# Weight units in 2 KB rows, the copy of y ahead of the unit's sums, and x loads ahead of y stores

## The diff under test

The units lie in DRAM as seven rows of 2 KB to a partition, in places of their own, instead of one run of 14 KB. VectorE copies the pair's first y before it makes the unit's sums, and so before the low parts. GpSimd issues both x loads ahead of the pair's y stores, the first of the next pair's among them.

```diff
-    w_units = nc.dram_tensor("w_units", (NU, P, 2 * 7 * 2 * P), F32, kind="Internal").ap()
+    w_units = nc.dram_tensor("w_units", (NU, 7, P, 2 * 2 * P), F32, kind="Internal").ap()
...
+        def in_pieces(part):
+
+            return part[:, :, :, :, :].rearrange("p a b c n -> p (a b c n)").bitcast(F32).rearrange("p (k m) -> p k m", k=7)
...
-                sp.dma_start(slot[slot_of(s)][:, :, :, :, :].rearrange("p a b c n -> p (a b c n)").bitcast(F32),
-                             w_units[UNITS[s], :, :]).then_inc(slot_loaded[slot_of(s)], 16)
+                sp.dma_start(in_pieces(slot[slot_of(s)]), w_units[UNITS[s], :, :, :].rearrange("k p m -> p k m")).then_inc(slot_loaded[slot_of(s)], 16)
...
-            def load_pair(i):
-                for par in range(2):
-
-                    pool.wait_ge(x_turned, 2 * i + par + 1)
-                    load_x(row_of(2 * i + 2 + par), par)
-
-            for par in range(2):
-                store_y(par, par, par * P, par == 0)
-            for i in range(1, SURE):
-                load_pair(i)
+            def load_next(j):
+
+                pool.wait_ge(x_turned, j - 1)
+                load_x(row_of(j), j % 2)
+
+            store_y(0, 0, 0, True)
+            load_next(4)
+            store_y(1, 1, P)
+            for i in range(1, SURE - 1):
+                load_next(2 * i + 3)
...
                 for t in range(3 * (i - 1), min(3 * i, NT)):
                     scatter_marks(t)
+                load_next(2 * i + 4)
                 store_pair(i)
...
-                act.dma_start(w_units[bass.ds(3 * p + n, 1), :, :].rearrange("a p f -> p (a f)"),
-                                  slot[n % 2][:, :, :, :, :].rearrange("p a b c n -> p (a b c n)").bitcast(F32)
-                                  ).then_inc(w_stored, 16)
+                act.dma_start(w_units[bass.ds(3 * p + n, 1), :, :, :].rearrange("a k p m -> p (a k) m"),
+                                  in_pieces(slot[n % 2])).then_inc(w_stored, 16)
...
+                    if n is None and i == 1:
+                        dense_order()
+                    keep_y(i, 0, 7)
                     if n is not None:
                         unit_lo(p, n)
                         if n < 2:
                             split_mo(2 * p + n)
-                    elif i == 1:
-                        dense_order()
-                    keep_y(i, 0, 7)
                     keep_y(i, 1, 0)
```

More of the change, by code:

```diff
@@ L633, in rest @@
             def rest(i):
-                with pool.If(nt > 2 * i):
-                    load_pair(i)
+                if i + 1 < TMAX // 2:
+                    with pool.If(nt > 2 * i + 2):
+                        load_next(2 * i + 3)
+                        load_next(2 * i + 4)
+                        store_pair(i)
+                        rest(i + 1)
+                    with pool.If(nt < 2 * i + 3):
+                        store_pair(i)
+                else:
                     store_pair(i)
-                    if i + 1 < TMAX // 2:
-                        rest(i + 1)
-            rest(SURE)
+            rest(SURE - 1)
             loaded = pool.value_load(n_tiles[0:1, 3:4], min_val=32, max_val=16 * (TMAX // 2 + 1))
             stored = pool.value_load(n_tiles[0:1, 2:3], min_val=32, max_val=16 * TMAX)
-            pool.wait_ge(x_loaded[1], loaded)
+            pool.wait_ge(x_loaded[0], loaded)
             pool.wait_ge(y_stored, stored)
```

## The program it belongs to

```python
x = attention(q, k, v)                       # 4 x 8 heads x 768 x 64 -> 3072 x 512
e_idx = np.argmax(x @ w_gate + modality_bias[modality_id], axis=1)
for e in range(8):
    h = np.maximum(x[e_idx == e] @ w1[e], 0.0)              # 512 -> 1024
    out[e_idx == e] = gate_w[e_idx == e, None] * (h @ w2[e])
h = np.maximum(np.maximum(out @ m_w1, out @ m_w2), out @ m_w3)   # 512 -> 768
result = h @ m_wout
```

## Baseline

| what | value |
|---|---|
| median of 3 runs | 924.25 us (924.23 to 924.34) |
| profiled execution | 923.85 us, span 921.8 us, granted clock 0.991 |
| TensorE busy | 888.7 us, 96% |
| VectorE, ScalarE, GpSimd busy | 54%, 38%, 15% |
| DMA queues q8 and q14, kind "instruction" | 37 packets of 0.61 MB in all, 61 of 0.50 MB |
| store of a unit, issue to landing (9) | 6.4 to 9.1 us, median 7.3 |
| load of a unit (19) | median 7.5 us |
| y store, x load | median 4.6 us, 3.0 us |
| chain of waits, from 382.27 us | copy of y 0.69, y store 7.55 (from 383.63), x load 3.02 (from 393.09) |
| granted clock from 396 to 402 us | 0.72 (1.00 in the stretches around) |

### One profiled run, no edit

One profiled execution on the slowest core, in us unless ns is written; L12 is line 12 of the kernel. 1 busy time (PEld: TensorE's weight loads), 2 busy tenths in 40 slices (PEclk: granted clock), 3 DMA queues, 4 the chain that ended last, 5 costly groups with the idle time before them and its releaser, 6 DMA issues.

```text
span 921.8 us, 15295 instructions
## 1 busy us (share of the span) xinstructions
PE 888.7 (96%) x5008; PEld 722.3 (78%) x5008; DVE 494.2 (54%) x1349; ACT 352.9 (38%) x823; POOL 137.5 (15%) x234
## 2 busy tenths in 40 slices
PE   8999999989999999999999969999999999999996
PEld 6787778764888878878888858887888887888875
DVE  7778787857543436644442764456525546245530
ACT  6777777753222224422221532223322214222221
POOL 4112222232122222021000100000200001100012
PEclk9999999999999999999999979999999999999999
DMA  4534444276514445745332225441324502155201
GB/s 148 180 112 134 156 134 157 99 245 245 197 46 149 148 151 182 262 152 177 130 128 79 84 105 204 162 160 44 116 103 170 226 4 92 46 189 210 80 35 60
DMA packets 38802, 126.79 MB, mean 138 GB/s; under 512 B 5504, under 2 KB 12464, under 8 KB 35120
## 3 DMA queue, kind: packets, MB, share of 16 engines
q1 hardware_dynamic: 22944, 76.60, 24.0%
q0 software_dynamic: 8992, 26.80, 8.4%
q10 hardware_dynamic: 6768, 22.29, 6.7%
HBM read 87.63 MB, written 38.04 MB: 136 GB/s over the span
## 4 chain that ended last, share of the span: by engine, by line
PE 56%; DVE 3%; ACT 1%; DMA 1%; issue 1%; POOL 0%; DVEq 0%; POOLq 0%; ACTq 0%
PE bank L909 9%; PE bank L911 9%; PE bank L910 9%; PE bank L758 9%; PE bank L760 8%; PE bank L759 8%; PE bank L787 1%; DMA y_dense<-y 1%; PE bank L872 1%; PE bank L753 1%; DVE w_lo L1680 1%; ACT t_hi L1280 0%; DVE t_lo L1853 0%; DMA xr<-x_sorted 0%; DVE t_raw L1847 0%
## 5 line engine op out<-in xcount | busy, mean ns | idle before, releaser
L1313 ACT ACTIVATE snap<-bank 128x512 f32<-128x512 f32 x81 | 48.4, 598 | 194.4 <-PE bank L911 194.4
L909 PE MATMUL bank<-t_hi,slot 128*128 128x512 f32 x216 | 84.7, 392 | 0.0
L910 PE MATMUL bank<-t_lo,slot 128*128 128x512 f32 x216 | 84.5, 391 | 0.0
L911 PE MATMUL bank<-t_hi,slot 128*128 128x512 f32 x216 | 84.5, 391 | 0.0
L758 PE MATMUL bank<-w_hi,hT_hi 128*128 128x512 f32 x192 | 77.3, 402 | 2.6 <-DVE w_lo L1680 2.6
L758 PE MATMUL bank<-w_hi,xT_hi 128*128 128x512 f32 x192 | 76.5, 399 | 2.9 <-DVE xT_lo L1706 2.9
L760 PE MATMUL bank<-w_hi,hT_lo 128*128 128x512 f32 x192 | 76.3, 397 | 0.0
L759 PE MATMUL bank<-w_lo,hT_hi 128*128 128x512 f32 x192 | 75.9, 396 | 0.0
L1435 DVE CUSTOM_DVE_ANT_0 masked<-bank,masks 128x264 f32<-128x264 f32 (+1 forms) x192 | 67.2, 404 | 15.8 <-PE bank L672 15.0
L760 PE MATMUL bank<-w_hi,xT_lo 128*128 128x512 f32 x192 | 75.0, 391 | 0.0
L759 PE MATMUL bank<-w_lo,xT_hi 128*128 128x512 f32 x192 | 74.8, 390 | 0.0
(11 more groups left out here) (256 smaller groups left out, 1803.0 us busy)
## 6 DMA issues: line engine op xcount, KB each, us to landing
slot<-w_units SPq DMA_DIRECT2D x19, 1792.0 KB, 7.5
w_units<-slot ACTq DMA_DIRECT2D x9, 1792.0 KB, 6.8
w_sb<-in_moe_w SPq DMA_DIRECT2D x5, 2048.0 KB, 10.2
xr<-x_sorted POOLq DMA_DIRECT2D x28, 256.0 KB, 3.0
y_dense<-y POOLq DMA_DIRECT2D x26, 256.0 KB, 4.6
v_in<-in_v_p SPq DMA_DIRECT2D x16, 384.0 KB, 3.0
yr<-y_dense SPq DMA_DIRECT2D x12, 512.0 KB, 4.5
kT<-in_k_t SPq DMA_DIRECT2D x15, 400.0 KB, 5.5
```

The lines of the kernel that those rows point to most:

```text
L909: pe.matmul(bank[to][:, :], a_hi, t_hi_of[:, c, :], start=first and c == 0, stop=False, skip_group_check=True)
L910: pe.matmul(bank[to][:, :], a_hi, t_lo_of[:, c, :], start=False, stop=False, skip_group_check=True)
L911: mm = pe.matmul(bank[to][:, :], a_lo, t_hi_of[:, c, :], start=False, stop=c == 1, skip_group_check=True)
L1313: act.activation(snap[k][:, :], bank[2 + 3 * (s % 2)][:, :], ACT.Copy).then_inc(snap_kept, 1)
```

## Measured

New time over old: 1.0096, so slower.

The changed kernel took 934.09 us (median of 5 runs, 931.52 to 934.20), against 924.25 us: 1.0096 times as long, with a 95% interval of 1.0084 to 1.0108. The execution that the profile of after shows is the shortest of the five, 931.52 us with a span of 929.9 us, so the profile accounts for 8.1 us of span and not for the last 2.6 us of the median.

What follows compares the result with a forecast made beforehand. TensorE, busy 96% of the span, was taken as the bound. About 4 us off for the x wait and its clock, kept if each turn waits about 1 us (2.5 us for both now), gave 920.2 us, 80% range 916 to 931.

Steps and rivals of the forecast that it cites:

- The wait for x goes, about 4 us off: In the routed-expert stage, TensorE's 2.2 us x wait and 1.7 us of lower clock go: about 4 us off.
- The turns of ScalarE's loop come 3 and 5 us later: At the loop's two turns, the later store by itself adds 8 us wait and 1 to 3 us clock.
- 2 KB rows let the instructions through: Gap after ScalarE's store shrinks from 7.2 us to about 3 us; each turn waits about 1 us; held likelier.
- The gap comes from the store under way: At ScalarE's loop turn, next instructions are fetched beside the store's 14 KB packets; next comes 7.57 us after the store.
- The sum: For the whole kernel, the change keeps about 4 us: 920.2 us, 80% range 916 to 931.
- the case that the gap stays: Instruction fetch stays at 7 us or more, both turns wait over 5 us, about 931 us; slower given 0.32.

## Review

### Why the prediction was wrong

The main cause of the loss: with the copy of y ahead of the unit's sums, VectorE waits for `down` before it begins the unit. ScalarE's store of the third unit, the last thing before its loop turns, therefore comes 3 to 5 us later, and with that store under way ScalarE takes some 10 us to turn the loop and copy the next x. TensorE waits for that x twice, 5.75 and 5.80 us instead of 2.24 and 0.31 us. With the copy put back behind the sums in the third pair of a turn alone, three of the nine pairs with units, the kernel took 920.69 us, 0.5% less than the kernel before measured beside it (924.97 us), where the whole change took 934.09 us, 1.0% more than the 924.25 us beside it.

1. *The wait for x goes, about 4 us off.* Right. The prediction named a chain from the sums over the copy of y and its store to the x load. After the change that wait of 2.17 us is gone, and so is the clock of 0.72 for 6 us that followed it (1.68 us). With the copy of y put back behind the sums in all pairs, the other two parts of the change alone gave 921.61 us against 924.97 us measured beside it, and the x wait stayed away. The copy ahead of the sums, which the prediction named as part of this gain, was not needed for it.

2. *The turns of ScalarE's loop come 3 and 5 us later, because the unit starts only behind the copy of y.* Right, and rightly sized: at the first turn the store went out 3.2 us later, and the waits at the two turns grew by 3.51 and 5.49 us. The prediction put the clock behind them at 1 to 3 us; it cost (1 - 0.79) x 6.9 = 1.45 us and (1 - 0.78) x 7.0 = 1.54 us, 3.0 in all. The step down is seen in the matmuls, which stand 0.43 us apart instead of 0.23 behind the second wait: the clock had gone to the lower of its two levels, 1.2 GHz, while TensorE had been idle for 5.8 us.

3. *2 KB rows let the instructions through, and the gap at the turn shrinks from 7.2 us to about 3 us.* This is the step that failed, and the forecast hung on it. The gap is the time from ScalarE's store of the unit to its next instruction, behind the turn. It shrank to 6.6 us only, and the way behind it, from the load of raw weights to the turned x, grew from 2.4 to 3.4 us, so that the whole way from the store to the turned x was longer, 10.4 us against 10.0. With 14 KB rows and all else as changed the kernel took 933.35 us: the rows are worth next to nothing. Nothing in the trace before had shown that a transfer's row size matters to the gap; that was only argued. What the trace showed was a gap of 7.2 us beside a store that takes 7.3 us to land. Shorter rows did let the first packet of the instruction queue start sooner, 3.4 us after the store's issue instead of 4.7 us, but ScalarE went on only 0.6 us sooner after it.

4. *The gap comes from the store under way.* This half of the reading held. With the store moved behind the turn, the first transfer of the next turn came 2.0 us after ScalarE's last work instead of 8.4 us, and the kernel took 918.04 us against 924.97 us for the kernel before beside it. With three of the seven rows ahead of the turn it came after 6.6 us, and the gap was 4.8 us. So the bytes under way count and the size of the rows hardly does. What part of the transfer path holds the instructions up stays open: three sevenths of the bytes left over half of the gap. The packets of the instruction queue, which the traces hold without saying for which engine, start 3.2 to 4.7 us after the store's issue; with three rows ahead they start as the last of its packets do, and ScalarE goes on 1.8 us later. That fits a fetch held up by the store, followed by a turn as long as without one, but no run moved the fetch alone.

The Trainium skill, "Runtime: NRT & Kernel Launch", section "Instruction fetch mechanics", says that a taken branch whose target is not among the instructions at hand forces a fetch by DMA before execution goes on. The trace agrees in that the gap stood only where the loop turns: in a pair inside the turn the same store and the next load were issued 0.48 us apart. The Trainium skill, "DMA: Bandwidth & Descriptors", section "Queues, rings and completion order", says that a DMA engine changes between queues only after a whole packet, which there holds many descriptors. What such a packet held here no run shows, so the rule does not settle what shorter rows do; the first packet of the instruction queue came 1.3 us sooner with them, and the gap shrank from 7.3 to 6.6 us.

5. *The sum.* From the profile of after: 3.51 + 5.49 us of waits and 3.0 us of clock lost, 2.17 + 1.68 us won, and 0.37 us more at a third wait for the low parts of the turned x (0.35 to 0.72 us) make 8.5 us; the span grew by 8.1 us. The prediction gave about 931 us for the case that the gap stays, and the profiled execution took 931.52; the median lies another 2.6 us higher. What the longer executions waited for was not seen. Two things are seen to vary between executions. The way from the raw weights to the turned x took 2.8 us at one turn and 4.1 us at the other of a single execution with 14 KB rows. And at 198 us, ahead of the pairs with units, the x wait was 1.7 us with the clock at 1.00 in the two profiles of before and after, but 1.8, 2.0 and 3.0 us with a clock of 0.79 from 198 to 206 us, another 1.7 us, in the three executions profiled with the store behind the turn, with the copy put back in the third pair, and with it put back in all.

### What to carry to other kernels

Before moving work later on an engine, look at what that engine's partner does next: here a copy moved forward pushed a store back, and the store stood right before a loop's turn, on whose far side lay work that the bottleneck waits for. A gap in the trace at a loop's turn is priced with the transfer under way beside it (from ScalarE's last work to its first transfer behind the turn, 8.4 us with the store and 2.0 us without); here it was cheaper to issue the large store behind the turn than ahead of it. And where a forecast hangs on one mechanism that no row shows, its failure belongs in the likely range, not at the edge.

### What the hardware showed that was not expected

Seven times as many rows cost the large transfers little: a unit's load went from 7.5 to 7.8 us and its store from 6.8 to 7.2 us in the median, and ScalarE's issue of it from 0.34 to 0.38 us.

A wait of about 2 us did not have the same price everywhere. After the x wait of 2.17 us in the kernel before TensorE's granted clock stood at 0.72 for 6 us; after a wait of 2.24 us there, and of 1.74 us with the copy put back, it stayed at 1.00. The six waits of 5.06 to 7.13 us at the turns (in the changed kernel, with 14 KB rows, and with three rows ahead) were each followed by matmuls at the lower clock.
